# VectorE's low weights of the second layer one slot after ScalarE's high ones, and two counts for the accumulators' read

**Profiler page.** The page is one execution under the profiler, slowest core; times in us unless marked ns, Lnnn a source line. Parts: engine busy times, 40 slices in busy tenths (PEclk is TensorE's granted clock), DMA queues, the critical chain, the costliest instruction groups (busy, mean ns, idle before and its releaser), DMA issues.

```text
span 1141.0 us, 21010 instructions
## 1 busy us (share of the span) xinstructions
PE 1102.5 (97%) x7472; PEld 1037.4 (91%) x7472; DVE 762.2 (67%) x1977; ACT 644.6 (56%) x1230; POOL 584.5 (51%) x657
## 2 busy tenths in 40 slices
PE   5988999999999999999999999899999999999998
PEld 4776899999999999999999999888999999999997
DVE  5777677677677677776721014678787877878775
ACT  5777666666556566656533336555555555555554
POOL 5888886766766676677544445322222222222222
PEclk9999999999999999999999999999999999999999
DMA  5453322122212222121010204310101001010000
GB/s 148 134 151 103 102 67 66 53 75 58 61 51 64 55 66 63 49 65 54 22 48 15 88 2 148 121 55 1 56 1 56 1 1 56 1 56 1 29 1 28
DMA packets 72969, 64.81 MB, mean 57 GB/s; under 512 B 26016, under 2 KB 58272, under 8 KB 72864
## 3 DMA queue, kind: packets, MB, share of 16 engines
q1 hardware_dynamic: 67952, 58.45, 18.0%
q10 hardware_dynamic: 4912, 5.01, 1.3%
HBM read 49.28 MB, written 13.63 MB: 55 GB/s over the span
## 4 chain that ended last, share of the span: by engine, by line
PE 85%; DVE 6%; ACT 4%; issue 2%; POOL 1%; DMA 1%; SPq 0%; POOLq 0%; ACTq 0%; DVEq 0%
PE acc L131 8%; PE acc L132 8%; PE acc L133 8%; PE hidden L131 7%; PE hidden L133 7%; PE hidden L132 7%; PE pT L947 6%; PE outs L976 3%; PE outs L977 3%; PE scores L131 3%; PE scores L133 3%; PE scores L132 3%; PE pT L133 3%; PE pT L131 3%; PE pT L132 3%; PE scores L936 3%
## 5 line engine op out<-in xcount | busy, mean ns | idle before, releaser
L540 POOL TENSOR_TENSOR g_lo<-g,g_hi 128x384 fp32r<-128x384 f32 x96 | 97.7, 1017 | 309.3 <-ACT g_hi L571 309.3
L514 POOL TENSOR_SCALAR probs<-probs,inv_sum,flat 128x576 f32<-128x576 f32 x144 | 120.6, 839 | 126.0 <-DVE inv_sum L793 125.6
L131 PE MATMUL hidden<-x_hi,w_hi 128*128 128x256 f32 x576 | 170.6, 296 | 2.4 <-DVE x_lo L818 1.6
L131 PE MATMUL acc<-g_hi,w_hi 128*128 128x256 f32 x576 | 163.9, 285 | 0.2 <-POOL g_lo L535 0.2
L132 PE MATMUL acc<-g_lo,w_hi 128*128 128x256 f32 x576 | 162.9, 283 | 0.0
L133 PE MATMUL acc<-g_hi,w_lo 128*128 128x256 f32 x576 | 162.7, 283 | 0.0
L133 PE MATMUL hidden<-x_hi,w_lo 128*128 128x256 f32 x576 | 162.6, 282 | 0.0
L132 PE MATMUL hidden<-x_lo,w_hi 128*128 128x256 f32 x576 | 162.4, 282 | 0.0
L757 DVE TENSOR_SCALAR_CACHE_REDUCE s_neg<-scores 128x576 f32<-128x576 f32 x126 | 94.9, 754 | 69.9 <-PE scores L937 69.9
L530 POOL TENSOR_TENSOR rg<-rg 128x256 f32<-128x256 f32 x144 | 100.9, 701 | 78.6 <-ACT rg L645 77.6
L571 ACT ACTIVATE pt_hi<-pT 128x640 fp32r<-128x640 f32 x108 | 76.2, 705 | 69.0 <-PE pT L947 65.3
(11 more groups left out here) (116 smaller groups left out, 3077.4 us busy)
## 6 DMA issues: line engine op xcount, KB each, us to landing
k_raw<-kT SPq DMA_DIRECT2D x64, 144.0 KB, 2.9
q_raw<-qT SPq DMA_DIRECT2D x62, 144.0 KB, 3.0
y<-w_in SPq DMA_DIRECT2D x26, 256.0 KB, 2.8
y<-w_out SPq DMA_DIRECT2D x26, 256.0 KB, 3.2
x<-y ACTq DMA_DIRECT2D x9, 512.0 KB, 2.9
x_raw<-x SPq DMA_DIRECT2D x6, 768.0 KB, 5.0
out<-y SPq DMA_DIRECT2D x18, 256.0 KB, 2.4
v_raw<-v SPq DMA_DIRECT2D x32, 128.0 KB, 2.7
```

What stands on the lines that cost most here:

```text
L131: pe.matmul(out, a_hi, b_hi, start=first, stop=False, **flags)
L514: pool.tensor_scalar(probs[:, t, :], probs[:, t, :], inv_sum[:, t:t + 1], flat[:, t:t + 1], ALU.mult, ALU.add).then_inc(probs_ready, 1)
L540: pool.tensor_tensor(g2_lo[:, k % GRING, :], g2[:, k % 2, :], g2_hi[:, k % GRING, :].bitcast(F32), ALU.subtract).then_inc(g2_split, 1)
```

**Timings so far.**

| | before |
|---|---|
| median of 3 | 1143.92 us |
| lowest and highest | 1143.78 and 1144.36 us |
| the profiled execution, its time / its span | 1142.87 / 1141.0 us |
| TensorE busy | 1102.5 us (97%) |
| VectorE busy | 762.2 us (67%) |
| ScalarE busy | 644.6 us (56%) |
| GpSimd busy | 584.5 us (51%) |
| chain that ended last | PE 85%, DVE 6%, ACT 4%, issue 2%, POOL 1%, DMA 1% |

**Task.**

```python
def _attn_ref(q, k, v, tau):                  # q, k, v: (4, 8, 576, 64)
    scores = scale * np.matmul(q, k.transpose(0, 1, 3, 2))
    thresh = np.max(scores, axis=-1, keepdims=True) - tau
    scores = np.where(scores >= thresh, scores, -1000000000.0)
    scores = scores - np.max(scores, axis=-1, keepdims=True)
    attn = np.exp(scores)
    attn = attn / (np.sum(attn, axis=-1, keepdims=True) + 1e-09)
    return np.matmul(attn, v)
def _moe_ref(x, w_in, w_out):                 # x: (2304, 512), w_in: (512, 2048), w_out: (2048, 512)
    h = x @ w_in
    r = np.maximum(h, 0.0)
    return (r * r) @ w_out
def _moe2_ref(x, w_in, w_out):                # the same sizes
    h = x @ w_in
    sp = np.where(h > 20.0, h, np.log1p(np.exp(np.minimum(h, 20.0))))
    return (h * np.tanh(sp)) @ w_out
```

**Patch.** VectorE's subtraction that makes the low part of a second-layer weight tile is issued one slot later than ScalarE's copy of the same tile (slots 183 to 198, before 182 to 197), at the same place within a slot: after `numerator` and ahead of `low_x1`. The semaphore `acc_read`, which both readers of the accumulators raised, becomes two. All that waited for both readers still does, but for the second layer's first product into `acc[0]`, which waits for ScalarE's read alone; VectorE's read is waited for ahead of the first write into `acc[1]`, in the second layer's second block.

```diff
-        acc_read = sem("acc_read")
+        first_acc_read = sem("first_acc_read")
+        second_acc_read = sem("second_acc_read")
...
-                copy(y[:, 0:2, :], acc[0].rearrange("p (t n) -> p t n", t=2)).then_inc(acc_read, 1)
-                act.wait_ge(acc_read, 2 * (b + 1))
+                copy(y[:, 0:2, :], acc[0].rearrange("p (t n) -> p t n", t=2)).then_inc(first_acc_read, 1)
+                act.wait_ge(first_acc_read, b + 1)
+                act.wait_ge(second_acc_read, b + 1)
...
                 dve.tensor_copy(y[:, 2:4, :], acc[1].rearrange("p (t n) -> p t n", t=2)
-                                ).then_inc(acc_read, 1)
+                                ).then_inc(second_acc_read, 1)
...
                     numerator(k)
-                if s in SECOND_AT:
-                    low_second_weights(SECOND_AT[s])
+                if s - 1 in SECOND_AT:
+                    low_second_weights(SECOND_AT[s - 1])
                 if s in SPLIT2_AT:
                     low_x1(*SPLIT2_AT[s])
...
                 if f == 0 and b > 0:
-                    pe.wait_ge(acc_read, 2 * b)
+                    pe.wait_ge(first_acc_read, b)
+                    pe.wait_ge(second_acc_read, b)
...
                     if k == 0 and t == 2:
-                        pe.wait_ge(acc_read, 2 * NB1)
+                        pe.wait_ge(first_acc_read, NB1)
+                    if k == FT and t == 0:
+                        pe.wait_ge(second_acc_read, NB1)
```

**Estimate beforehand.** The prediction took TensorE, busy for 97% of the span, to set the time. Its terms, 2.9 + 1.5 - 1.0 = 3.4 us gained, gave 1140.5 us, with a range from 1138.8 to 1142.8.

**Outcome.** Run time stayed within half a per cent, down by 0.33%.

| | before | after |
|---|---|---|
| median of 6 | 1144.41 us | 1140.18 us |
| lowest and highest | 1143.78 and 1145.42 us | 1139.58 and 1141.58 us |
| the profiled execution, its time / its span | 1142.87 / 1141.0 us | 1141.58 / 1139.8 us |

The ratio is 0.9967, with a 95% interval from 0.9956 to 0.9977: faster by 2.6 to 5.0 us. The three executions of before that were timed beside the new kernel are counted with the first three.

The account below looks back on a forecast made before the run.

Parts of the forecast that it names:

- wait at the seam: Before TensorE's first product into the third accumulator bank: the wait shrinks from 3.49 to about 0.6 us, gaining 2.9 us.
- half-clock stretch: TensorE's half clock right after that wait, 0.50 from 741 to 744, goes away, gaining another 1.5 us.
- given back: First four weight slots: low activations ahead of low weights delay raw loads and ScalarE, costing 1.0 us of new TensorE waits.
- some 1.5 us sooner: Where the two layers meet, ScalarE, released earlier, reads its accumulator bank some 1.5 us before 737.90; TensorE waits for that alone.
- The strongest way to end slower: Late loads delay each other around the ring; TensorE waits near 1 us in several slots, losing some 5 us: 1144.7; slower 0.06.

**Why the prediction was right in its number and wrong about what set the end.**

Times in this part count from one event that the change doesn't touch, ScalarE's read of the eighth block's accumulators (683.57 before, 685.57 after). "The way to the end" is from there to the end of the profiled span, 457.43 us before and 454.23 after. A step of the second layer is named by TensorE's first matmul of its second product; step 0 runs into the wait at the seam, step 1 is the first behind it.

It forecast 1140.5 us, and 1140.18 was measured. The forecast: TensorE's 3.49 us wait at the seam shrinks to 0.6 us (gain 2.9), the half-clock stretch behind it goes (gain 1.5), and 1.0 us is given back by weight loads that start later; sum 3.4 us. The traces give 3.2 us. That the number came out is in part luck: two of its terms were priced on TensorE's path alone, where by themselves they are worth nothing.

**The main cause.** At the seam the second layer's steps are paced by a serial chain: VectorE's nonlinearity, ScalarE's exponentials and high parts, GpSimd's low part. Before, VectorE in each of the five slots that also make weights waited 1.6 us for ScalarE's high weights, which ScalarE makes only after that slot's exponentials:

```profile
744.62 1.23 DVE L813 TENSOR_TENSOR w_lo<-y,w_hi 128x1024 fp32r<-128x1024 f32 x1 [1.60 <-ACT w_hi L571]
```

The chain of waits of the changed kernel, from the seam on (pieces of 0.02 us left out), shows what came in place of that:

```profile
742.45 0.48 DVE num L843
742.95 0.56 DVE h_num L846
743.50 1.69 DVE w_lo L815
745.19 0.47 DVE capped L837
745.66 0.48 DVE ratio L853
746.16 0.57 DVE ratio L856
746.75 0.56 DVE g L861
```

VectorE goes from one step to the next without an idle piece, in 4.9 us a slot instead of 6.0. From its first `capped` operation to the one nine slots later it took 49.31 us before and 44.86 us after, 4.45 us less. Timeline of VectorE, two lines before and two after:

```profile
721.65 0.56 DVE L835 TENSOR_SCALAR capped<-scores 128x384 f32<-128x384 f32 x1 [0.61 <-PE scores L133]
770.96 0.55 DVE L835 TENSOR_SCALAR capped<-scores 128x384 f32<-128x384 f32 x1
...
724.84 0.56 DVE L837 TENSOR_SCALAR capped<-scores 128x384 f32<-128x384 f32 x1 [3.38 <-PE scores L133]
769.70 0.55 DVE L837 TENSOR_SCALAR capped<-scores 128x384 f32<-128x384 f32 x1
```

TensorE entered the seam 1.18 us later than before, and 4.45 - 1.18 = 3.27, which within 0.02 us is what step 8 moved by (91.29 to 88.04). Steps 7 and 8 wait for the chain in both kernels, 0.35 and 0.35 us before, 0.34 and 0.35 after; from step 8 to the end it is 366.14 us before and 366.19 after.

**The wait at the seam: right in size, wrong as the thing that set the end.** It went from 3.49 to 0.55 us, with 0.6 forecast. But it stood in parallel to the chain. With the two counts alone, the subtractions left in their old slot, it fell to 2.17 us and step 1 came 1.13 us earlier, and the kernel took 1145.14 us, a ratio of 0.9999 to the kernel before: TensorE met the chain at steps 5 to 8 and lost it all. With the wait left at 3.49 us and the chain relieved behind the seam, by making the next block's activation tiles in every other slot, the way to the end became 1.23 us shorter. So TensorE's own path had 1.2 us of slack against the chain: a gain on TensorE's path alone was worth nothing, and one on the chain alone at most those 1.2 us. The 3.2 us came because the move shortened both at once: in the changed kernel, an idle stretch of 4.05 us put back on TensorE's path alone made the way to the end 458.66 us, longer than before. TensorE's path gained 3.3 us at step 1 and the chain 3.25 at step 8; with 1.2 us of slack, about 2 us on TensorE's path would have been enough for the same end. Nothing in the prediction makes the two gains nearly equal: it priced TensorE's alone and never compared them. ScalarE's read did come some 1.5 us sooner by the move itself, as forecast: 1.56 us with the old order kept in the first eleven slots. In the changed kernel the late weight loads leave 0.37 us of it.

**The slow clock: its cause right, its price not a price of its own.** An idle stretch of 4.05 us, put back into the changed kernel by one more wait, brought the granted clock of 0.50 back (half of the full 2.4 GHz), with few transfers under way as well as with many, so TensorE's idleness is what goes with it; the kernel took 1145.60 us. The price on TensorE's path was right too: step 1 came 3.30 us earlier, the shorter wait and the late loads make 2.94 - 1.18 = 1.76 of that, and 1.54 are left for the clock. But they were no gain of their own at the end. With the two counts and the chain relieved (1142.09 us), the clock stayed at 1.00 behind a wait of 2.11 us, and TensorE then waited 1.52 us for the chain three steps later. Nor are executions without the slow stretch clearly faster. With the two counts alone, six executions had a mean granted clock of 1.000 and a median of 1144.88 us, and six had 0.999 and 1145.14 us. With the relief added, five had 1.000 and 1142.98 us, and four 0.998 and 1142.09 us. The Trainium skill, "TensorE: Matmul & The Clock Gate", Part 1, says that the gate halves the clock by how busy the engine has lately been, and that the stretches it judges run free of the kernel. The runs fit this: one wait of 2.17 us was followed by 0.50 and another of 2.11 us, in a nearly equal kernel, was not. Why the one and not the other stays open.

**What is given back: right, and a little larger.** The prediction put 1.0 us on the new order in the first four weight slots, by later loads; measured at step 0 are 1.18 us. In the first four weight slots the low activations go ahead of the low weights, so each raw half of the buffer comes free later. From the fifth slot to the tenth VectorE has little else to do, and the subtraction follows ScalarE's copy at once in both orders. The third and fourth subtractions also take 1.64 us instead of 1.23, beside a GpSimd subtraction, which the prediction left out. ScalarE's waits for its loads rose from at most 1.23 us to 1.78, and TensorE stalled for its rectification. With the old order kept in the first eleven slots the stall vanished and the way to the end fell by 1.19 us, to 453.04; the median, 1140.14 us, does not show it, so its size rests on one trace.

**The two counts: credited with part of the gain, worth none here.** In the changed kernel VectorE's copy ends only 0.2 us behind ScalarE's, since both engines come to it together. With the move and one common count the wait was 0.78 instead of 0.55 us and the way to the end 454.19 instead of 454.23 us. The clock times neither confirm nor refute this: 1141.96 us and ratio 0.9973 with one count, 1140.18 us and 0.9967 with two, and the intervals overlap.

**The strongest way to end slower did not come.** It had TensorE wait near 1 us in several slots, for a loss of some 5 us (with gains of 4.4 us that is 1144.5 us, not its 1144.7). The late loads did delay each other, and TensorE fell behind in three steps, but by 0.29, 0.27 and 0.62 us.

**What to carry to other kernels.**

A wait of the busiest engine, and a slow clock behind it, are worth removing only as far as the engine would not be stopped again a few steps later: look for small waits (0.35 us here) at widened intervals (4.8 us where a step takes 4.2), and compare the serial chain that ends there before pricing the wait. When one engine's operation waits for another's of the same slot, moving it one slot later takes the wait out of the loop (6.0 to 4.9 us a slot), but only where its output is not what lets the next load start; keep the old order where a ring of buffers hangs on it. Line two profiles up at an event that the change doesn't touch, as the time ahead of it varied by 4.2 us, more than the 3.2 us that the traces give the change.

**What the runs showed of the hardware that was not expected.**

VectorE's low-weight subtraction of 128x1024 takes 1.22 us alone and 1.76 us while GpSimd subtracts. Timeline of VectorE and GpSimd after:

```profile
727.06 1.22 DVE L815 TENSOR_TENSOR w_lo<-y,w_hi 128x1024 fp32r<-128x1024 f32 x1
733.12 1.76 DVE L815 TENSOR_TENSOR w_lo<-y,w_hi 128x1024 fp32r<-128x1024 f32 x1
...
732.78 1.02 POOL L541 TENSOR_TENSOR g_lo<-g,g_hi 128x384 fp32r<-128x384 f32 x1 [2.23 <-ACT g_hi L572]
```

GpSimd's operation ends at 733.80, 0.68 us into VectorE's, which is 0.54 us longer for it. The Trainium skill, "SBUF — State Buffer", section "SBUF: two separate sides", says that a VectorE operation with two SBUF inputs and a GpSimd operation that reads SBUF take turns on a shared pair of ports, each holding it for its whole length. The trace agrees in direction and nearly in size: the 0.54 us are a little less than the 0.68 us of overlap. Where VectorE comes first it is GpSimd that waits: beside VectorE's subtraction of 699.29 to 700.93 GpSimd's took 1.60 us, and 0.74 us alone.

```profile
699.92 1.60 POOL L536 TENSOR_TENSOR g_lo<-rg,g_hi 128x256 fp32r<-128x256 f32 x1
```

Before, the subtraction of the seam waited for ScalarE and ran clear of GpSimd at 1.23 us; the move put it next to GpSimd, so five subtractions cost about 0.5 us more each and the chain gained less than the idle time that was taken out.
